# A TensorE loop over attention rounds 3 to 16, and a low part of w_out made by VectorE and GpSimd after GpSimd has copied dispatch weights

### Which function is being tuned?

```python
# attention, B,H,S,D = 4,8,768,64; chunks of 32 queries see 8 memory keys and 16+32+8 keys
a = softmax(q_c @ k_full.T / 8);  attn = a @ v_full            # -> x: 3072 x 512
# soft MoE, 8 experts x 4 slots
logits = x @ phi
d = softmax(logits, axis=0);  slot_input = d.T @ x             # 32 x 512
slot_out[e] = relu(slot_input[e] @ w1[e]) @ w2[e]
c = softmax(logits, axis=1);  x = c @ slot_out                 # 3072 x 512
# SoLU block, d_ff = 1024
h = x @ w_in;  solu = h * softmax(h)
out = ((solu - mean) / sqrt(var + 1e-6) * g_ln) @ w_out
```

### Which lines change?

TensorE: only rounds 0 to 2 are written out; the loop has seven passes (k = 0 to 6), rounds 3 to 16, with more conditions and with semaphore counts computed from k. Round 15 and round 16 leave the straight code behind the loop. The slots of a batch come behind the turning of the probabilities instead of ahead of it, and all of them go to bank 6. w_out: GpSimd copies the first two ctiles ahead of all else, then scales chunks 4 to 7 and later makes their Wl; ScalarE makes Wh of chunks 0 to 3 straight from the raw weights in one pass instead of two; VectorE makes Wl of chunks 0 to 3 in passes between the steps of tile 0.

```diff
-            for n, value in enumerate((1e-9, 1e-6, 1.0 / F2, -0.5)):
+            pool.memset(cst[:, 0:1], 1e-9).then_inc(xT_out, 1)
+            for n, value in enumerate((1e-6, 1.0 / F2, -0.5), 1):
...
-            for c in range(W_ACT, FC2):
+            pool.wait_ge(ct_out, NG)
+            for i in range(2):
+                stage(i, i)
+            for c in range(W_DVE, FC2):
                 pool.wait_ge(wout_in[c // (FC2 // 2)], 16)
                 pool.tensor_scalar(wraw[:, c, :], wraw[:, c, :], g_sb[:, c:c + 1], None, ALU.mult)\
-                    .then_inc(w_scaled_pool, 1)
-            def lows(first, last):
-
-                for c in range(first, last):
-                    pool.wait_ge(w_high, c + 1)
-                    pool.tensor_tensor(Wl[:, c, :], wraw[:, c, :], Wh[:, c, :].bitcast(F32), ALU.subtract)\
-                        .then_inc(w_low, 1)
-
-            lows(0, 1)
-
-            pool.wait_ge(ct_out, NG)
-            pool.wait_ge(m_sum, 2)
-            for i in range(2):
-                stage(i, i)
-            lows(1, 4)
+                    .then_inc(w_scaled, 1)
             pool.wait_ge(h_ready, 1)
             stage(2, 0)
-            lows(4, FC2)
+            for c in range(W_DVE, FC2):
+                pool.wait_ge(w_scaled, c - W_DVE + 1)
+                pool.wait_ge(w_high, c + 1)
+                pool.tensor_tensor(Wl[:, c, :], wraw[:, c, :], Wh[:, c, :].bitcast(F32), ALU.subtract)\
+                    .then_inc(w_low_pool, 1)
...
+                b = batch_at(it, 6)
+                if b is not None and b < B - 1:
+                    act.wait_ge(slot_mm, b + 1)
+                    act.activation(acc[0:QR, b, :], psum[0:QR, 6, :], ACT.Copy).then_inc(slot_out, 1)
...
                             .then_inc(f_ready, 1)
-                b = batch_at(it, 5)
-                if b is not None and b < B - 2:
-                    act.wait_ge(slot_mm, b + 1)
-                    act.activation(acc[0:QR, b, :], psum[0:QR, 6, :], ACT.Copy).then_inc(slot_out, 1)
-                if it == G + 2:
-                    act.wait_ge(slot_mm, B - 1)
-                    act.activation(acc[0:QR, B - 2, :], psum[0:QR, 0, :], ACT.Copy).then_inc(slot_out, 1)
...
-                    if c < W_ACT:
+                    if c < W_DVE:
                         act.wait_ge(wout_in[c // (FC2 // 2)], 16)
-                        act.activation(wraw[:, c, :], wraw[:, c, :], ACT.Copy, scale=g_sb[:, c:c + 1])\
-                            .then_inc(w_scaled_act, 1)
-                        act.wait_ge(w_scaled_act, c + 1)
+                        act.activation(Wh[:, c, :], wraw[:, c, :], ACT.Copy, scale=g_sb[:, c:c + 1])\
+                            .then_inc(w_high, 1)
                     else:
-                        act.wait_ge(w_scaled_pool, c - W_ACT + 1)
-                    act.activation(Wh[:, c, :], wraw[:, c, :], ACT.Copy).then_inc(w_high, 1)
+                        act.wait_ge(w_scaled, c - W_DVE + 1)
+                        act.activation(Wh[:, c, :], wraw[:, c, :], ACT.Copy).then_inc(w_high, 1)
...
-            prepare(0, 1)
             for n in range(2):
                 act.wait_ge(m_sum, n + 1)
                 act.activation(Mst[0:2 * NS, n * 512:(n + 1) * 512], psum[0:2 * NS, 4 + n, :], ACT.Copy)\
                     .then_inc(m_high, 1)
-            prepare(1, 4)
+            prepare(0, 4)
...
+            def w_lows(first, last):
+
+                for c in range(first, last):
+                    dve.wait_ge(w_high, c + 1)
+                    dve.scalar_tensor_tensor(out=Wl[:, c, :], in0=wraw[:, c, :], scalar=g_sb[:, c:c + 1],
+                                             in1=Wh[:, c, :].bitcast(F32), op0=ALU.mult, op1=ALU.subtract)\
+                        .then_inc(w_low, 1)
+
+            w_lows(0, 1)
...
                     dve.tensor_reduce(negmax[:, p, :], hb, AX.X, ALU.max, negate=True).then_inc(nm_ready, 1)
+                if isinstance(i, int) and i == 0:
+                    w_lows(1, 3)
...
+                if isinstance(i, int) and i == 0:
+                    w_lows(3, W_DVE)
...
-            def turn_p(g, p, scores_next):
+            def turn_p(g, p, kw_next, shifted_next):
 
                 wait(pe, p_out, g)
                 pe.wait_ge(exped, g + 1)
                 for t in range(T):
-                    if t == T - 1 and scores_next:
-                        pe.wait_ge(kw_set, g * 2 + 6)
-                        pe.wait_ge(shifted, g + 2)
+                    if t == T - 1:
+                        pe.wait_ge(kw_set, kw_next)
+                        pe.wait_ge(shifted, shifted_next)
                     last = pe.transpose(psum[:, 2 + t // 4, t % 4 * P:(t % 4 + 1) * P],
                                         Z[:, p, t].rearrange("q h k -> q (h k)"), ident)
                 last.then_inc(p_turned, 1)
 
-            def plain_round(it):
-
-                if it < G:
-                    if it < 2:
...
+            def first_round(it):
+
+                if it < 2:
+                    pe.wait_ge(kw_set, it * 2 + 2)
+                    wait(pe, shifted, it)
+                scores(it % 2)
+                if it == 2:
+                    wait_pv(0, 0, 16)
+                    pv(0)
+                if it >= 1:
+                    turn_p(it - 1, it - 1, it * 2 + 4, it + 1)
 
             pe.wait_ge(fixed_in, 16)
-            for it in range(5):
-                plain_round(it)
-            with pe.Fori(1, 6) as k:
+            for it in range(3):
+                first_round(it)
+            with pe.Fori(0, 7) as k:
                 for odd in range(2):
                     it = k * 2 + (3 + odd)
-                    scores(1 - odd)
-                    with pe.If(k % 2 == 0):
-                        if odd == 0:
+                    if odd == 0:
+                        scores(1)
+                        with pe.If((k % 2) * 8 < k):
                             logits(k // 2, it - 1)
-                        else:
+                    else:
+                        with pe.If(k < 6):
+                            scores(0)
+                        with pe.If((k % 2) * 8 < k):
                             pe.wait_ge(d_out, k // 2)
                             pe.wait_ge(l_out, k // 2)
                     if odd == 0:
                         with pe.If(k >= 3):
-                            pe.wait_ge(slot_out, (k - 1) // 2)
-                    pe.wait_ge(xT_out, it - 3)
+                            pe.wait_ge(slot_out, (k * 7) // 16)
+                    pe.wait_ge(xT_out, it - 2)
                     wait_pv(it - 2, 1 - odd, k * 16 + (16 + 16 * odd))
                     for slot in range(HP):
                         with pe.If(k % HP == slot):
                             turn_x(2 * slot + odd)
                     pv(1 - odd)
                     if odd == 0:
-                        with pe.If(k % 2 == 0):
...
-                    else:
-                        for b in range(2):
-                            with pe.If(k == 2 * b + 2):
-                                slots_of(b, it - 2)
-                    turn_p(it - 1, odd, True)
-            plain_round(15)
-            pe.wait_ge(d_out, B - 1)
-            pe.wait_ge(l_out, B - 1)
-            pe.wait_ge(x_done, 14)
-            pe.wait_ge(xT_out, 13)
-            turn_x(13 % (2 * HP))
-            wait_pv(14, 0, 16 * 8)
-            pv(0)
-            turn_p(15, 1, False)
-            slots_part(0, 0, 0)
+                    m = (k * 15 + 5) // 16
+                    turn_p(it - 1, odd, m * 4 + (10 + 2 * odd), m * 2 + (4 + odd))
+                    if odd == 1:
+                        with pe.If(k % 4 == 2):
+                            slots_of(0, it - 2)
+                        with pe.If(k == 4):
+                            slots_of(1, it - 2)
+
             wait_pv(15, 1, 16 * 8)
...
-            pe.wait_ge(xT_out, 14)
+            pe.wait_ge(slot_out, B - 1)
+            pe.wait_ge(xT_out, 14 + 1)
             turn_x(14 % (2 * HP))
-            slots_part(0, 0, 1).then_inc(slot_mm, 1)
             pe.wait_ge(x_done, G)
-            pe.wait_ge(xT_out, 15)
+            pe.wait_ge(xT_out, 15 + 1)
             turn_x(15 % (2 * HP))
             for c in range(DC):
                 if c == DC - 1:
...
-                            pe.wait_ge(w_low, c + 1)
+                            if c < W_DVE:
+                                pe.wait_ge(w_low, c + 1)
+                            else:
+                                pe.wait_ge(w_low_pool, c - W_DVE + 1)
```

More of the change, by code:

```diff
@@ L161, in program @@
         win_in = [sem(f"win_in{n}") for n in range(2)]
-        w_scaled_act, w_scaled_pool = sem("w_scaled_act"), sem("w_scaled_pool")
-        W_ACT = 5
+        w_scaled, w_low_pool = sem("w_scaled"), sem("w_low_pool")
+        W_DVE = 4
         wout_in = [sem(f"wout_in{h}") for h in range(2)]
@@ L637, in logits @@
             def logits(done, p_left):
-                pe.wait_ge(xT_out, done * HP)
```

(5 more changed lines are left out.)

### Where does the old version spend its time?

How to read it: one execution, slowest core, us unless ns; L and a number is a source line. 1 busy time by engine, 2 the same in 40 slices (tenths; PEclk the granted TensorE clock), 3 DMA queues, 4 the chain that set the end, 5 groups by cost and what they waited for, 6 DMA issues and landing times.

```text
span 377.8 us, 11113 instructions
## 1 busy us (share of the span) xinstructions
PE 311.2 (82%) x4588; PEld 226.7 (60%) x4588; DVE 179.7 (48%) x290; ACT 159.5 (42%) x269; POOL 92.9 (25%) x220
## 2 busy tenths in 40 slices
PE   1484578878787579999652999999999999999995
PEld 1363456566565242343211788888888888888884
DVE  0453334455573148200125576675765757657540
ACT  1223222435345031130065555656556556565551
POOL 3131111131310000000048633242332422424220
PEclk9999868989999698999965699999999999999999
DMA  8979867999996896999930001001010010100101
GB/s 318 363 246 355 281 204 272 341 361 366 417 327 216 330 423 248 427 373 359 409 128 0 0 29 57 28 28 56 28 56 28 28 56 28 54 30 28 56 28 58
DMA packets 14617, 70.23 MB, mean 186 GB/s; under 512 B 1536, under 2 KB 1664, under 8 KB 12928
## 3 DMA queue, kind: packets, MB, share of 16 engines
q1 hardware_dynamic: 14592, 69.87, 49.2%
HBM read 63.58 MB, written 6.29 MB: 185 GB/s over the span
## 4 chain that ended last, share of the span: by engine, by line
PE 73%; issue 11%; DMA 6%; DVE 3%; ACT 3%; POOL 2%; SPq 2%; DVEq 0%; POOLq 0%; ACTq 0%
PE psum L901 35%; PE psum L829 6%; PE psum L624 5%; PE psum L915 5%; PE psum L663 5%; PE psum L705 4%; DMA wraw<-in_w_out_dram 4%; PE psum L648 4%; PE psum L888 3%; PE psum L632 2%; PE psum L685 2%; DMA fixed<-in_fixed_dram 2%; SPq L271 1%; PE psum L860 1%; POOL wraw L310 1%
## 5 line engine op out<-in xcount | busy, mean ns | idle before, releaser
L901 PE MATMUL psum<-Wh,utH 128*128 128x512 f32 x192 | 77.7, 405 | 0.8 <-DVE utL L586 0.8
L901 PE MATMUL psum<-Wl,utH 128*128 128x512 f32 x192 | 75.5, 393 | 0.0
L901 PE MATMUL psum<-Wh,utL 128*128 128x512 f32 x192 | 75.5, 393 | 0.0
L586 DVE TENSOR_TENSOR utL<-psum,utH 128x512 fp32r<-128x512 f32 x48 | 33.1, 691 | 56.2 <-ACT utH L451 56.2
L442 ACT ACTIVATE e_sb<-psum,negmax 128x1024 f32<-128x1024 f32 x24 | 26.8, 1116 | 37.1 <-DVE negmax L595 37.1
L901 PEld LDWEIGHTS psum<-Wh,utH 128*128 128x128 f32 x192 | 36.6, 191 | 8.3 <-DVE utL L586 1.5
L299 POOL COPY kW<-qk 128x1344 f32<-128x1344 f32 x16 | 20.9, 1309 | 82.5 <-DMA qk<-in_qk_dram 82.5
L901 PEld LDWEIGHTS psum<-Wl,utH 128*128 128x128 f32 x192 | 36.5, 190 | 7.9
L901 PEld LDWEIGHTS psum<-Wh,utL 128*128 128x128 f32 x192 | 36.6, 191 | 6.8
L663 PE MATMUL psum<-vW,PT 64*32 64x65 f32 x1536 | 22.1, 245 | 16.9 <-issue 16.9
L624 PE MATMUL psum<-kW,qk 64*32 64x64 f32 x1536 | 23.1, 261 | 14.4 <-DMA fixed<-in_fixed_dram 7.7
(11 more groups left out here) (116 smaller groups left out, 422.8 us busy)
## 6 DMA issues: line engine op xcount, KB each, us to landing
qk<-in_qk_dram SPq DMA_DIRECT2D x16, 784.0 KB, 6.7
vW<-in_v_dram SPq DMA_DIRECT2D x16, 780.0 KB, 5.7
ring<-in_w_dram SPq DMA_DIRECT2D x24, 512.0 KB, 7.1
slot<-in_w_dram SPq DMA_DIRECT2D x6, 2048.0 KB, 12.4
ring<-in_w_dram SPq DMA_DIRECT2D x3, 2048.0 KB, 11.1
out_dram<-o_sb SPq DMA_DIRECT2D x24, 256.0 KB, 2.0
slot<-in_w_dram SPq DMA_DIRECT2D x2, 1024.0 KB, 8.6
w_in_sb<-in_w_in_dram SPq DMA_DIRECT2D x2, 1024.0 KB, 13.5
```

Of the source, the lines that this page charges most:

```text
L586: dve.tensor_tensor(utL[:, pp, cs, :].rearrange("p c t -> p (c t)"), psum[:, 4 + half, :], utH[:, pp, cs, :].bitcast(F32).rearrange("p c t ...
L901: last = pe.matmul(psum[:, 6 + p, :], a[:, p, c, :], w[:, c, :], start=(c == 0 and a is utH and w is Wh), stop=(c == FC2 - 1 and w is Wl))
```

### How fast was the old version?

| | us |
|---|---|
| runs, median of 3 | 378.48 (374.11 to 379.35) |
| the profiled execution | 379.56 |
| its span | 377.8 |
| PE busy | 311.2 (82%) |
| DVE / ACT / POOL busy | 179.7 / 159.5 / 92.9 |
| chain that ended last: PE, issue, DMA | 73%, 11%, 6% of the span |

### What did the forecast say?

The last stage, with TensorE busy almost throughout, and attention's tail before the experts set the end. 3.6 + 1.6 + 4.2 + 0.6 = 10.0 us from 378.5 gave 368.5 us, range 362 to 376.

### Faster or slower?

The edit saved 4.4% of the run time.

| | before | after |
|---|---|---|
| runs, median | 378.38 us (374.11 to 379.35) | 362.23 us (357.93 to 367.09) |
| ratio | | 0.9557, 95% interval 0.9492 to 0.9623 |
| the profiled execution | 379.56 us | 361.6 us |
| its span | 377.8 us | 359.7 us |

(The ratio is taken over the runs in the faster of two states, which leaves out the run of 367.09 us; the median of all four is therefore a little higher.)

The account below looks back on a forecast made before the run.

Parts of the forecast that it names:

- Rounds 3 to 6: TensorE loop: rounds 3 and 4 become the first pass (20.1 for 15.5 us), 5 and 6 repeated (13.9 for 20.1); 1.6 us gained.
- From round 15 to the experts: Behind the loop: with less code only one of two stalls (2.13 and 4.24 us) stays; 4.2 us gained.
- matmuls at a higher clock: Behind the loop: matmuls run at the higher clock; about 0.6 us gained.
- DMA limiting the later rounds: Rounds 7 and 8: DMA's share is 0.91 already, which limits what rounds can gain; no size given.
- First tile: First h matmul, held by GpSimd's ctile copy, starts 4.3 us earlier; 0.7 us taken back for VectorE's low parts; net 3.6 us.
- The way to the other side: 14 loop rounds cost 1 us more each, longer first-pass fetch, stall stays; only 3.6 us remain: about 389 us; slower 0.05.

Follow-up runs that it names:

- the loop alone: Longer TensorE loop and the slots' new place, w_out as in the kernel before; 365.43 us against 379.52, ratio 0.9648.
- The w_out part alone: Loop and slots of the kernel before, with the whole w_out part of the change; 374.79 us against 377.46, ratio 0.9916.

### Why was the prediction wrong: the loop was worth twice what was counted?

The main cause of the measured gain is the longer TensorE loop: alone it takes the kernel to 0.9648 of its time, about 13.3 of the 16.8 us, because less code is run for the first time. TensorE's instructions come by DMA in packets of about 16 KB, and while they are missing it stands still in the middle of a series. The change cuts the packets of the instruction queue from 19 to 13 and the standstills in scores and PV from 21.4 to 6.3 us; in each of 18 stalls inside PV series, in four kernels, such a packet starts 2.2 to 2.5 us before TensorE goes on. Writing the loop body twice, with the same matmuls in the same order, put the packets, the standstills and the time back, at the front (rounds 5 and 6 from 11.5 to 19.3 us, kernel 0.970 of before instead of 0.956) and at the end (round 15 to the experts from 26.6 to 31.9 us, kernel 0.969). The intervals of these ratios just overlap that of the changed kernel, so the proof lies in the stretches, the stalls and the packets of the traces, which leave little room for another cause.

The Trainium skill, "Runtime: NRT & Kernel Launch", section "Instruction fetch mechanics", has TensorE's instruction memory filled in 16 KiB blocks, sequentially, with a stall when a taken branch leaves what is held. The packet size agrees. That crossing a block is mostly hidden, as the page says, does not hold in this kernel, where straight code stalled for up to 4.24 us and six of the ten packets between 24 and 60 and between 105 and 130 us went with a stall of over 2 us.

The forecast had counted 6.4 us for the loop (1.6 + 4.2 + 0.6) and 3.6 for the first tile. Point by point:

- **Rounds 3 to 6, forecast 1.6 us, measured 5.7** (6.3 with the loop alone). This is the step that failed. The prediction took rounds 7 and 8 (13.90 us) as what rounds 5 and 6 would take in a repeated pass. But rounds 7 and 8 also do the logits and slots of a batch; in a repeated pass rounds 5 and 6 took 11.5 us. In the kernel before, the two repeated passes that have neither had taken 12.6 us (at a granted clock of 0.86) and 10.3, which would have made the term 2.9 to 5.2 us. The first pass, put at 20.1 us from rounds 5 and 6 of the kernel before, took 18.4. The idea was right, the term was mis-sized by 4.1 us.
- **From round 15 to the experts, forecast 4.2 + 0.6 us, measured 5.6.** Of the two stalls in the written-out code behind the loop, 2.13 and 4.24 us, the shorter was to stay; neither did. Part of the term was 0.6 us for matmuls at a higher clock: the granted clock of the stretch rose from 0.89 to 0.96. The loop alone took this stretch to 27.5 us, the changed kernel to 26.6 and 26.2 in two executions.
- **DMA limiting the later rounds**, named as a limit without a price. Half right: DMA's share was 1.01 in rounds 7 and 8, and in the first trace rounds 7 to 14 took 1.4 us longer. With the loop alone they did not (49.6 against 50.0 us).
- **First tile, forecast 3.6 us net:** 4.3 us for an h matmul that no longer waits behind GpSimd's other work, less 0.7 us for a low part on VectorE. The w_out part alone measured 3.2 us (0.9916), and the difference between the whole change and the loop alone is 3.4 us. The h matmul did start as soon as Mst was complete. But the gain is the copies' order alone: the loop with only the two copies put first measured 0.951 (0.944 to 0.958), the whole change 0.956 and 0.955. The low part that delays the next tile took 0.76 us where it began just ahead of GpSimd's and 1.75 where it began behind one.
- **The way to the other side** (1 us for each loop round from conditions and computed counts) did not come: rounds 7 to 14, all in the loop before and after, took 49.6 us with the new loop alone. The idle time ahead of the turning of x, which only rounds in the loop have, went from 9.1 to 10.8 us.

Of the 16.8 us the two parts measured alone account for 13.3 + 3.2. Not settled: why TensorE's clock was lower at the start of the experts in both executions of the changed kernel, where this stretch took 47.4 us, against 43.7 to 46.4 in four relatives with the same loop body.

### What carries over to other kernels?

Idle time inside a long series of one instruction, with no releaser, at a place run for the first time, is a sign of missing instructions (idle time ahead of a series, in every pass of a loop, is not: it stayed here); compare the packets of the instruction queue by stretch, and join written-out rounds with a loop that is there already. To test it, write the same loop body twice and change nothing else. When a round's cost is read from a neighbour, compare the work (the busy column and its counts) first: the forecast's error was to read from two rounds with 30% more busy time, while passes with the same count of matmuls could be read from the same trace.

### What did the runs show of the hardware?

- Passes of the loop after the first fetched no packet on TensorE's instruction queue (0 between 60 and 105 us in every kernel of the table), though a second copy of the body brought two or three packets of 16 KB.
- A VectorE pass with two inputs in SBUF, 128x512, took 0.76 us when it began 0.19 us ahead of a GpSimd pass of the same kind, which then took 1.70 us instead of about 1.27; it took 1.75 us when it began 0.51 us behind one. A reduce from PSUM beside GpSimd kept its 1.21 us. The Trainium skill, "SBUF — State Buffer", section "SBUF: two separate sides", describes an exclusive lock on ports that the two engines share, held by the one that starts first; these rows agree. Beside GpSimd's scaling, which reads one tensor and a column of factors, the VectorE pass took 0.74 and 0.75 us and once 1.18, in both executions of the changed kernel; those rows don't show a full lock.
- The granted clock of the 5.5 us behind the first product was 1.00 in one execution of the changed kernel (2.4 GHz) and 0.69 in another, a mean of both levels, after TensorE had been busy 4.02 us in the 10.5 and 11.4 us before; what decides between them is not shown.
